# Attention and two MoE layers on one core: the loading queue issues the copies of a head pair in another order

### Which function is being tuned?

```python
def _attn_ref(q, k, v, proj):                # q, k, v: (2, 8, 768, 64), proj: (64, 6)
    q_bits = (np.einsum('bhsd,dk->bhsk', q, proj) > 0).astype(np.int64)
    k_bits = (np.einsum('bhsd,dk->bhsk', k, proj) > 0).astype(np.int64)
    powers = 2 ** np.arange(n_bits)
    q_bucket, k_bucket = np.sum(q_bits * powers, axis=-1), np.sum(k_bits * powers, axis=-1)
    mask = q_bucket[:, :, :, None] == k_bucket[:, :, None, :]
    scores = np.where(mask, scale * np.matmul(q, k.transpose(0, 1, 3, 2)), -1000000000.0)
    scores = scores - np.max(scores, axis=-1, keepdims=True)
    attn = np.exp(scores)
    attn = attn / (np.sum(attn, axis=-1, keepdims=True) + 1e-09)
    return np.matmul(attn, v)

def reference(...):                          # float32 throughout
    x = attn_out.transpose(0, 2, 1, 3).reshape(1536, 512)
    h = x @ w_in                             # (512, 2048)
    x = (h * (1.0 / (1.0 + np.exp(-1.702 * h)))) @ w_out
    # then: top 2 of 8 experts for each token, out += weight * (relu(x @ w1[e]) @ w2[e])
```

### What was edited?

The mask copies get semaphores of their own (masks_a_in, masks_b_in), and the six copies of the second head's parts are counted on two (asm_bq for the three of q, asm_bk for the three of k), so that each consumer waits for the copies that it needs. The sums' store is issued before the first head's copies and their read back after them. The load of the next k moves ahead of the second head's copies, and its wait is for the split of k (k_low). VectorE's copy of the turned sums comes one step earlier.

```diff
             def load_k(p):
-                at_least(sp, asm_a, 128 * p)
-                at_least(sp, asm_b, 128 * p)
+                at_least(sp, k_low, p)
                 at_least(sp, pair_scaled, p - 2)
                 sp.dma_start(KF[:, :], kt[p]).then_inc(k_loaded, 16)
...
-            def all_b(p):
+            def parts_b(p):
                 at_least(sp, s_ready, 2 * QT * p)
-                place(QA[1], C, QHI, C, asm_b)
-                place(QA[1], A, QLO, C, asm_b)
-                place(KA[1], C, KLO, C, asm_b)
-                place(KA[1], A, KHI, C, asm_b)
-                place(QB[1], A, QHI, C, asm_b)
-                place(KB[1], A, KHI, C, asm_b)
-                place(QB[1], SHARE, BITS, mask_rows(1, 0), asm_b)
-                place(KB[1], SHARE, BITS, mask_rows(1, 1), asm_b)
-
-            def spread_sums(p):
+                place(QA[1], C, QHI, C, asm_bq)
+                place(QB[1], A, QHI, C, asm_bq)
+                place(QA[1], A, QLO, C, asm_bq)
+                place(KA[1], C, KLO, C, asm_bk)
+                place(KA[1], A, KHI, C, asm_bk)
+                place(KB[1], A, KHI, C, asm_bk)
+
+            def masks_b(p):
+                place(QB[1], SHARE, BITS, mask_rows(1, 0), masks_b_in)
+                place(KB[1], SHARE, BITS, mask_rows(1, 1), masks_b_in)
+
+            def store_sums(p):
 
                 sp.wait_ge(sums_turned, p + 1)
                 sp.dma_start(sums[p], TURNED[0:2 * QT, :]).then_inc(sums_stored, 16)
+
+            def load_sums(p):
+
                 sp.wait_ge(sums_stored, 16 * (p + 1))
+                at_least(sp, k_low, min(p + 3, PAIRS))
+                at_least(sp, pair_scaled, p)
                 for n, rows in enumerate((A, C)):
                     sp.dma_start(RSP[rows, :].rearrange("p (a b) -> p a b", b=P),
...
             for p in range(PAIRS):
+                if p >= 2:
+                    store_sums(p - 2)
                 parts_a(p)
                 if p >= 2:
-                    spread_sums(p - 2)
+                    load_sums(p - 2)
                 if p:
                     load_v(p)
                 if p + 1 < PAIRS:
                     load_q(p + 1)
                 masks_a(p)
-                all_b(p)
                 if p + 1 < PAIRS:
                     load_k(p + 1)
+                parts_b(p)
+                masks_b(p)
                 if p % 2 == 0 and p // 2 + 1 < CPE:
                     load_chunk(0, p // 2 + 1, w_in[:, 0:F], w_out, 0, 0)
...
# GpSimd, split_qk(p)
-                pool.wait_ge(asm_a, 128 * p)
-                pool.wait_ge(asm_b, 128 * p)
+                pool.wait_ge(asm_a, 96 * p)
+                pool.wait_ge(asm_bq, 48 * p)
                 pool.wait_ge(q_scaled, p + 1)
                 high(QHI[:, :], QF[:, :], [S], q_high)
                 pool.wait_ge(q_high, p + 1)
                 pool.tensor_tensor(QLO[:, :], QF[:, :], QHI[:, :].bitcast(F32), ALU.subtract).then_inc(q_low, 1)
                 pool.wait_ge(k_loaded, 16 * (p + 1))
+                pool.wait_ge(asm_bk, 48 * p)
                 high(KHI[:, :], KF[:, :], [S], k_high)
...
# VectorE, bits(m, bank) and dve_step(g)
-                at_least(dve, asm_a, 128 * (m // 2))
-                at_least(dve, asm_b, 128 * (m // 2))
+                at_least(dve, masks_a_in, 32 * (m // 2))
+                at_least(dve, masks_b_in, 32 * (m // 2))
...
-                p, at = divmod(g - 6, 6)
+                p, at = divmod(g - 5, 6)
                 if at == 0 and 0 <= p < PAIRS - 1:
                     sums_out(p)
...
# TensorE, scores(u)
                 if j == 0:
-                    pe.wait_ge(asm_b if n else asm_a, 128 * (h // 2 + 1))
+                    if n:
+                        pe.wait_ge(asm_bq, 48 * (h // 2 + 1))
+                        pe.wait_ge(asm_bk, 48 * (h // 2 + 1))
+                    else:
+                        pe.wait_ge(asm_a, 96 * (h // 2 + 1))
+                    pe.wait_ge(masks_b_in if n else masks_a_in, 32 * (h // 2 + 1))
```

More of the change, by code:

```diff
@@ L279, in build @@
         asm_a = sem("asm_a")
-        asm_b = sem("asm_b")
+        asm_bq = sem("asm_bq")
+        asm_bk = sem("asm_bk")
+        masks_a_in = sem("masks_a_in")
+        masks_b_in = sem("masks_b_in")
         s_ready = sem("s_ready")
@@ L452, in masks_a @@
                 sp.wait_ge(bits_ready, 2 * (p + 1))
-                place(QB[0], SHARE, BITS, mask_rows(0, 0), asm_a)
+                place(QB[0], SHARE, BITS, mask_rows(0, 0), masks_a_in)
                 sp.wait_ge(keys_ready, 2 * (p + 1))
-                place(KB[0], SHARE, BITS, mask_rows(0, 1), asm_a)
-            def all_b(p):
+                place(KB[0], SHARE, BITS, mask_rows(0, 1), masks_a_in)
+            def parts_b(p):
                 at_least(sp, s_ready, 2 * QT * p)
-                place(QA[1], C, QHI, C, asm_b)
-                place(QA[1], A, QLO, C, asm_b)
-                place(KA[1], C, KLO, C, asm_b)
-                place(KA[1], A, KHI, C, asm_b)
-                place(QB[1], A, QHI, C, asm_b)
-                place(KB[1], A, KHI, C, asm_b)
-                place(QB[1], SHARE, BITS, mask_rows(1, 0), asm_b)
-                place(KB[1], SHARE, BITS, mask_rows(1, 1), asm_b)
-            def spread_sums(p):
+                place(QA[1], C, QHI, C, asm_bq)
[8 more added lines that the diff above has]
+            def store_sums(p):
                 sp.wait_ge(sums_turned, p + 1)
                 sp.dma_start(sums[p], TURNED[0:2 * QT, :]).then_inc(sums_stored, 16)
+            def load_sums(p):
                 sp.wait_ge(sums_stored, 16 * (p + 1))
+                at_least(sp, k_low, min(p + 3, PAIRS))
+                at_least(sp, pair_scaled, p)
                 for n, rows in enumerate((A, C)):
@@ L501, in _ @@
                 masks_a(p)
-                all_b(p)
                 if p + 1 < PAIRS:
                     load_k(p + 1)
+                parts_b(p)
+                masks_b(p)
                 if p % 2 == 0 and p // 2 + 1 < CPE:
                     load_chunk(0, p // 2 + 1, w_in[:, 0:F], w_out, 0, 0)
-            spread_sums(PAIRS - 2)
-            sp.wait_ge(asm_a, 128 * PAIRS)
-            sp.wait_ge(asm_b, 128 * PAIRS)
+            store_sums(PAIRS - 2)
+            load_sums(PAIRS - 2)
+            sp.wait_ge(asm_a, 96 * PAIRS)
+            sp.wait_ge(asm_bq, 48 * PAIRS)
+            sp.wait_ge(asm_bk, 48 * PAIRS)
             sp.wait_ge(s_ready, UNITS - QT)
```

### What does the profiler show before the change?

The page is one execution under the profiler, slowest core; times in us unless marked ns, Lnnn a source line. Parts: engine busy times, 40 slices in busy tenths (PEclk is TensorE's granted clock), DMA queues, the critical chain, the costliest instruction groups (busy, mean ns, idle before and its releaser), DMA issues.

```text
span 974.9 us, 14460 instructions
## 1 busy us (share of the span) xinstructions
PE 904.9 (93%) x4928; PEld 776.6 (80%) x4928; DVE 411.0 (42%) x687; ACT 344.7 (35%) x639; POOL 520.8 (53%) x259
## 2 busy tenths in 40 slices
PE   3998999979999999999999729999999999999995
PEld 2997989979988887778777628888888888888884
DVE  3897989969832232222222474222222222222221
ACT  1886878868821221112111302222222222222220
POOL 1658476673486000000019139897939398894654
PEclk8998999989999999999999859999999999999999
DMA  8555665535571010001031421472313145141593
GB/s 211 155 122 156 163 154 163 130 104 137 191 275 62 0 39 6 1 1 43 2 116 57 162 97 55 146 287 70 147 67 150 63 154 194 59 169 44 163 237 55
DMA packets 47624, 112.24 MB, mean 115 GB/s; under 512 B 6325, under 2 KB 6409, under 8 KB 47562
## 3 DMA queue, kind: packets, MB, share of 16 engines
q1 hardware_dynamic: 35338, 85.66, 28.7%
q0 software_dynamic: 6176, 14.43, 6.1%
q10 hardware_dynamic: 6048, 11.27, 3.1%
HBM read 68.69 MB, written 24.42 MB: 96 GB/s over the span
## 4 chain that ended last, share of the span: by engine, by line
PE 79%; DMA 5%; DVE 5%; SPq 4%; POOL 2%; ACT 2%; issue 1%; POOLq 0%; ACTq 0%; DVEq 0%
PE H L1496 6%; PE H L1498 6%; PE Y L1517 6%; PE H L1497 6%; PE Y L1519 6%; PE Y L1518 6%; PE HP L1346 5%; PE HP L1348 4%; PE HP L1347 4%; PE O L1269 4%; PE PT L1255 4%; PE YP L1366 4%; PE YP L1367 4%; PE YP L1368 4%; SPq L430 4%; DMA KB<-BITS 4%
## 5 line engine op out<-in xcount | busy, mean ns | idle before, releaser
L563 POOL TENSOR_TENSOR W<-RAW,NIL 128x2048 fp32r<-128x2048 f32 (+1 forms) x44 | 144.8, 3291 | 243.5 <-DMA RAW<-in_w_dram 243.4
L615 POOL TENSOR_TENSOR W<-RAW,W 128x2048 fp32r<-128x2048 f32 (+1 forms) x44 | 184.9, 4202 | 3.5
L985 DVE TENSOR_TENSOR HP<-HP,SG 128x512 f32<-128x512 f32 x48 | 33.6, 699 | 166.7 <-ACT SG L791 166.7
L900 DVE TENSOR_TENSOR PLO<-PT,PHI 128x512 fp32r<-128x512 f32 x144 | 98.2, 686 | 10.6 <-ACT PHI L749 8.2
L1496 PE MATMUL H<-W,TXH 128*128 x248 | 99.9, 403 | 1.8 <-DVE TXL L1173 1.8
L1517 PE MATMUL Y<-W,THH 128*128 x248 | 99.4, 401 | 2.0 <-DVE THL L1179 2.0
L749 ACT ACTIVATE PHI<-PT 128x512 fp32r<-128x512 f32 x144 | 85.9, 597 | 38.3 <-PE PT L1255 36.5
L895 DVE TENSOR_REDUCE NMX<-SP 128x1 f32<-128x768 f32 x96 | 90.4, 942 | 20.8 <-PE SP L1245 20.8
L858 ACT ACTIVATE THH<-TH 128x512 fp32r<-128x512 f32 x62 | 33.7, 596 | 180.0 <-DVE STG L1184 161.5
L1498 PE MATMUL H<-W,TXL 128*128 x248 | 97.2, 392 | 0.0
L1497 PE MATMUL H<-W,TXH 128*128 x248 | 97.2, 392 | 0.0
(11 more groups left out here) (218 smaller groups left out, 1827.9 us busy)
## 6 DMA issues: line engine op xcount, KB each, us to landing
RAW<-in_w_dram SPq DMA_DIRECT2D x32, 1024.0 KB, 9.6
result_slots<-ZERO SPq DMA_DIRECT2D x1, 7936.0 KB
result_slots<-STG ACTq DMA_DIRECT2D x31, 256.0 KB, 2.8
RAW<-in_w_in_dram SPq DMA_DIRECT2D x4, 1024.0 KB, 8.0
RAW<-in_w_out_dram SPq DMA_DIRECT2D x4, 1024.0 KB, 6.7
QF<-in_qt_dram SPq DMA_DIRECT2D x8, 384.0 KB, 5.4
KF<-in_kt_dram SPq DMA_DIRECT2D x8, 384.0 KB, 3.1
VF<-in_vt_dram SPq DMA_DIRECT2D x8, 384.0 KB, 5.0
```

What stands on the lines that cost most here:

```text
L563: pool.tensor_tensor(out, src, nil.to_broadcast(shape), ALU.add).then_inc(done, 1)
L615: pool.tensor_tensor(W[:, bass.ds(part + WPART + off, size)], RAW[slot * 2 + which][:, bass.ds(off, size)], W[:, bass.ds(part + off, size) ...
```

### What were the times without the change?

| | |
|---|---|
| median of 3 runs | 969.64 us (967.26 to 976.81) |
| the profiled execution's own time | 976.65 us |
| its span in the profile | 974.9 us |
| TensorE (PE) busy | 904.9 us, 93% |
| VectorE, ScalarE, GpSimd busy | 411.0, 344.7 and 520.8 us |
| queue of the copies and loads (q1) | 35338 packets, 85.66 MB, 28.7% |
| TensorE idle before the first scores matmul (L1244) | 16.1 us in 4 stops, released by the DMA KB<-BITS |

### Faster or slower?

Change in run time: -0.48%.

The changed kernel took 965.25 us in the median (962.92 to 966.77, 17 runs), the kernel before 969.5 us (964.76 to 976.81, 17 runs). The ratio is 0.9952, 95% interval 0.9936 to 0.9967: by the ratio the kernel is faster by about 4.7 us (by the medians 4.3), a third of the 13.6 us forecast, and the time lies outside the range of 950 to 964 us. The two profiled executions, 976.65 and 966.51 us, lie further apart than the medians; why is part of the answer.

What follows compares the result with a forecast made beforehand. The prediction took TensorE, busy nearly all the time in the attention stage, as the bound: 969.6 us less 16.7 us of stops and low clock is 953, plus 3 us taken back gives 956 us, range 950 to 964.

Steps and rivals of the forecast that it cites:

- The stops would go: TensorE at pairs' first heads: key masks land 4 to 5 us earlier, against stops of at most 4.69 us.
- Their worth, 16.7 us: Attention stage, first 260 us: TensorE's stops, 10.2 us together, plus low clock after the two long ones, 3.1 and 3.4 us.
- What the early split brings: GpSimd's split of the next queries waits only for the third copy, not the last of eight; counted as 1 us.
- The early store as the cause: Sums' store issued before first-head copies, about 4 us of issuing, hides its 3.31 us landing ahead of the masks.
- The danger named, the k load behind GpSimd's read of RSP: Second heads in six pairs begin 2 us late each, ending about 984 us; slower by over 1%: chance 0.04.

### Why the stops went as forecast and the gain was a third of it

**Main cause of the measured outcome.** The change takes away TensorE's stops at the first heads of pairs, worth 8 to 9 us, and about half of that is given back on VectorE, which leaves the 4.7 us measured. GpSimd's split of the next pair's q and k now begins 3 to 6 us earlier, counted from the first scores of the second head before it, right when VectorE adds 1e-9 to the 128x6 row sums. This tensor_scalar takes 0.16 us alone, and 0.98 to 1.60 us behind a running GpSimd operation, in six pairs. The reciprocals, for which TensorE waits (2.1 us in all), and the next row maxima stand behind it on VectorE, and exponentials and transposes behind those; the first heads of these pairs last 14.03 to 14.64 us instead of 13.25 to 13.27: 5.7 us together. With the addition left out, the changed kernel took 958.59 instead of 965.25 us, all these first heads came down to 13.25 to 13.27 us, and the kernel before gained only 2.8 us from the same edit (966.79 us against 969.6). The difference, about 4 us, is what the new coincidence costs; from so few runs its size is uncertain by about as much, and the length of the first heads is the firmer evidence.

**The stops would go: right.** The forecast said that the masks would gain 4 to 5 us against stops of at most 4.69 us. The three stops after the start-up (3.59, 1.95 and 4.69 us) are gone, and the granted clock is 1.00 where it was 0.69 and 0.66. The gain came in another way than reckoned, though. Counted from the first scores of the second head before, the masks are issued only 1.2 to 2.3 us earlier, 10.0 to 10.1 us after them, since the queue then waits for their bits. The rest is a quicker landing: before, TensorE was released 7.1, 5.6 and 8.5 us after the issue; now it waits for nothing 4.8 us after it. Why they land quicker was not tried.

**Their worth, 16.7 us (13.6 after 3 us were taken back): mis-sized.** This term came from one trace, of an execution that took 976.65 us while the median was 969.5. A second trace of the same kernel, of an execution of 972.14 us, has stops of 3.55, 1.20 and 1.82 us and a granted clock of 0.83 in both windows: 6.6 us and 3.4 us, 10.0 together. The runs say 8 to 9 us (966.79 to 958.59 us with the addition left out of both kernels). The forecast saw the 7 us over the median and took off only 3; all 7 would have left 9.7 us. That is hindsight: stops and clock are not all that varies, since the second trace began its first scores 1.3 us later and still took 4.5 us less.

**What the early split brings: its sign was missed.** The forecast counted 1 us of gain from GpSimd's earlier start, asked only which copies would start earlier, and put what it does to VectorE at nothing; it cost about 4 us. It did not ask which operations of VectorE would now fall under GpSimd's. The clue was in the trace before: the same addition took 0.16 us in pair 3, and 1.39, 1.08, 0.88 and 1.03 us in four places where GpSimd was at work (0.30 and 0.28 us in two more). The Trainium skill, "SBUF — State Buffer", section "Who interferes with whom", states the rule: VectorE in a two-port mode and GpSimd share an exclusive pair of ports, and whichever issues second blocks for the whole of the other's instruction; it lists tensor_scalar among the operations that can enter such a mode. The traces agree: the addition began at 139.99 us, under a GpSimd operation of 139.74 to 141.56 us, and lasted to 141.59; all six end so, within 0.03 us. That the operation runs in such a mode here is inferred from that section; no run shows the mode itself. The tensor_tensor and reduce operations of VectorE, on PSUM here, kept 0.69 and 0.95 us throughout.

**The early store as the cause: wrong as the only one.** The forecast gave the gain to the sums' store, whose landing (3.31 us) it saw hidden. With the store put back alone the kernel took 965.21 us and no stop returned. With GpSimd's split put back alone it took 963.81 us and no stop returned either, and the first heads took 13.25 to 13.27 us, since GpSimd was late enough again. Only with both back did 8.9 us of stops return (974.62 us), the masks being issued late again (11.4 to 12.7 us after the second head's first scores). With the other orders changed, each of the two parts by itself is enough to hide the stops, and of the two only the early split moves GpSimd's work over the addition.

**The danger named, the k load behind GpSimd's read of RSP: not in the changed kernel.** The queue waits there 1.7 us in all. With the store put back alone it waited 9.9 us and the time stayed at 965.21 us; with store and split both put back it waited 10.9 us, and that kernel was slower than the one before by 0.58%. The wait can grow, then, but no run shows that it costs time by itself; the k load alone was not tried.

**The rest.** Behind the attention stage, the times from the first to the last up-projection matmul of the expert layer are 370.0 to 370.4 us in three traces and 372.2 to 372.3 us in the others. Both traces of the kernel before have 370.0, its variant without the addition 372.2, and the changed kernel with the store put back 370.4, so this is not the change's; it hides or adds 2 us in a comparison of two single traces.

### What carries over to other kernels?

Before an engine is started earlier, look at what the others do at that time: on VectorE a tiny operation can last as long as a large one of GpSimd. A term that comes from waits and clock of a single trace needs a second trace, above all where that execution lies far from the median. And where two parts of a change may hide the same wait, put each back alone and then both; where one put back alone changes nothing, that does not show that it does nothing.

### What was not expected of the hardware?

A VectorE tensor_scalar of 128x6 elements took up to 1.79 us behind GpSimd's operation (with the store put back), against 0.16 us alone, while a reciprocal of the same size and place took 0.18 us in the middle of such an operation. The low clock after a stop is no fixed price: behind a stop of 3.59 us the mean granted clock of the 10 us from 80 us on was 0.69, behind one of 3.55 us it was 0.83, and behind stops of 2.48 and 2.66 us, in the kernel before without the addition, it stayed 1.00. Where five stops of 8.9 us in all came back, with store and split both put back, the profile named nobody as releaser, though TensorE waits there for copies, on two semaphores.
